# Slot one-hots in 16 bits with tiles innermost in pairs, scaled by ScalarE four tiles at a time

### What does this kernel compute?

```python
def _moe_ref(x, w_gate, w_noise, noise, w1, w2):          # N, D, E, F = 7168, 192, 8, 1024
    noisy_logits = x @ w_gate + np.log1p(np.exp(x @ w_noise)) * noise
    top2 = np.argpartition(-noisy_logits, 2, axis=1)[:, :2]
    top2_w = ...                                          # softmax of the two logits
    for e in range(E):
        for k in range(2):
            mask = top2[:, k] == e
            h = np.maximum(x[mask] @ w1[e], 0.0)
            out[mask] += top2_w[mask, k, None] * (h @ w2[e])
    return out

def _moe2_ref(x, expert_emb, tau, w1, w2):
    logits = normalized(x) @ normalized(expert_emb).T / tau
    expert_idx = np.argmax(logits, axis=1)                # one expert for each token
    gate_w = ...                                          # softmax probability of it
    for e in range(E):
        mask = expert_idx == e
        h = np.maximum(x[mask] @ w1[e], 0.0)
        out[mask] = gate_w[mask, None] * (h @ w2[e])
    return out

def reference(**kwargs):
    attn_out = _attn_ref(...)                             # 7 taps, softmax weights for 8 heads; x is 2 x 3584 x 192
    return _moe2_ref(x=_moe_ref(x=attn_out.reshape(B * S, D), ...), ...)
```

### Which lines change?

The one-hots, the scaled one-hots and the constant they are compared with become bf16, and hold two tiles side by side in the innermost dimension. Eight tiles are made at a time instead of four, in two comparisons (hi first). ScalarE scales four tiles in one instruction, all by the code of the first; a code is an integer placed in the upper 16 bits of a float, so that a doubling adds 128 to it, which is one tile. The four tiles of a quad are summed in four banks, and VectorE joins the banks by a product with 1, 2, 4, 8 and a maximum, and takes the integer out of the bits. For this the rows of `token_rows` are numbered tile by tile (`t * 128 + p`) instead of by token, and mixture 1 works out the token's number for its stores. The gates are finished after the first group of eight tiles instead of after the third group of four.

```diff
-ONEHOTS = 4
+ONEHOTS = 8
+PAIR = 2
+QUAD = 4
+GATES_AT = 1
+CODE_MIN = 71 * 128
...
-        column_no = sb("column_no", [P, P], BF16)
+        column_no = sb("column_no", [P, P, PAIR], BF16)
...
-                hots.append([sb(f"hots{m}_{u}", [P, 2, ONEHOTS, P], kind, routing) for u in range(HOT_BUFS)])
-                hi_rows.append([sb(f"hi_rows{m}_{u}", [P, ONEHOTS, max(HI_COLS)], kind, routing) for u in range(HOT_BUFS)])
+                hots.append([{"lo": sb(f"hots{m}_{u}_lo", [P, pairs, P, PAIR], BF16, routing),
+                              "hi": sb(f"hots{m}_{u}_hi", [P, pairs, HI_COLS[m], PAIR], BF16, routing)} for u in range(HOT_BUFS)])
+                hi_rows.append([sb(f"hi_rows{m}_{u}", [P, pairs, HI_COLS[m], PAIR], BF16, routing) for u in range(HOT_BUFS)])
...
-        token_view = lambda a: a.rearrange("(b p j) d -> b p j d", b=B, p=P)
+        tile_rows = lambda a, t, n: a.rearrange("(t p) d -> p t d", p=P)[:, t:t + n]
...
-                    sp.dma_start(token_view(token_rows[0][k * N:(k + 1) * N])[b, :, jj * GROUP:(jj + 1) * GROUP, 0:D],
-                                 stage[g % 2][:]).then_inc(rows_stored[g % 2], 16)
+                    sp.dma_start(tile_rows(token_rows[0], k * T + g * GROUP, GROUP)[:, :, 0:D], stage[g % 2][:]).then_inc(rows_stored[g % 2], 16)
...
                 for k in range(CHOICES[m]):
-                    for b in range(B):
-                        sp.dma_start(token_view(token_rows[m][k * N:(k + 1) * N])[b, :, :, D:D + 1],
-                                     gate[k][:, b * J:(b + 1) * J].unsqueeze(2), allow_slow_non_contiguous=True).then_inc(gates_stored[m], 16)
+                    sp.dma_start(tile_rows(token_rows[m], k * T, T)[:, :, D:D + 1], gate[k][:].unsqueeze(2),
+                                 allow_slow_non_contiguous=True).then_inc(gates_stored[m], 16)
...
-                sp.dma_start(rows[:, g * GROUP:(g + 1) * GROUP, :],
-                             token_view(token_rows[1][0:N])[b, :, jj * GROUP:(jj + 1) * GROUP, 0:D]).then_inc(x1_in[g], 16)
+                sp.dma_start(rows[:, g * GROUP:(g + 1) * GROUP, :], tile_rows(token_rows[1], g * GROUP, GROUP)[:, :, 0:D]).then_inc(x1_in[g], 16)
...
+            gp.iota(row_code_i[:], [[P, CHOICES[0] * T]], base=CODE_MIN, channel_multiplier=1).then_inc(consts_step, 1)
+            pool.wait_ge(consts_step, 3)
+            gp.tensor_scalar(row_code_i[:], row_code_i[:], 65536.0, None, ALU.mult).then_inc(consts_ready, 1)
...
                 for g in range(n):
+                    pe.wait_ge(hots_ready[m], g + 1)
                     pe.wait_ge(hi_rows_ready[m], g + 1)
+                    lo, hi = hots[m][g % HOT_BUFS]["lo"], hi_rows[m][g % HOT_BUFS]
                     for i in range(ONEHOTS):
-                        ins = mm(banks[:, 2, 0:cols], hots[m][g % HOT_BUFS][:, 1, i, :], hi_rows[m][g % HOT_BUFS][:, i, 0:cols],
-                                 start=g == 0 and i == 0, stop=g == n - 1 and i == ONEHOTS - 1)
+                        pair, j = divmod(i, PAIR)
+                        ins = mm(banks[:, 2 + i % QUAD, 0:cols], lo[:, pair, :, j], hi[:, pair, :, j],
+                                 start=g == 0 and i < QUAD, stop=g == n - 1 and i >= ONEHOTS - QUAD)
                     ins.then_inc(hots_used[m], 1)
...
                 for g in range(CHOICES[m] * T // ONEHOTS):
-                    act.wait_ge(hots_ready[m], g + 1)
+                    act.wait_ge(hi_hots_ready[m], g + 1)
                     if g >= HOT_BUFS:
                         act.wait_ge(hots_used[m], g - HOT_BUFS + 1)
-                    for i in range(ONEHOTS):
-                        t = g * ONEHOTS + i
-                        ins = sc.activation(hi_rows[m][g % HOT_BUFS][:, i, 0:cols],
-                                            hots[m][g % HOT_BUFS][:, 0, i, 0:cols].bitcast(F32), ACT.Copy, scale=row_table[m][:, t:t + 1])
+                    for q in range(ONEHOTS // QUAD):
+                        t = g * ONEHOTS + q * QUAD
+                        of_quad = lambda a: a[:, q * QUAD // PAIR:(q + 1) * QUAD // PAIR].rearrange("p a c i -> p (a c i)")
+                        ins = sc.activation(of_quad(hi_rows[m][g % HOT_BUFS]), of_quad(hots[m][g % HOT_BUFS]["hi"]), ACT.Copy,
+                                            scale=row_code_i[:, t:t + 1].bitcast(F32))
                     ins.then_inc(hi_rows_ready[m], 1)
...
-                    if g == HOT_BUFS:
+                    if g == GATES_AT:
                         finish_gates()
                     tiles = slice(g * ONEHOTS, (g + 1) * ONEHOTS)
-                    if cols == P:
-                        shape = [P, 2, ONEHOTS, P]
-                        v.tensor_tensor(hots[m][g % HOT_BUFS][:], column_no[:].unsqueeze(1).unsqueeze(1).to_broadcast(shape),
-                                        slot_hl[:, :, tiles].unsqueeze(3).to_broadcast(shape), ALU.is_equal).then_inc(hots_ready[m], 1)
-                    else:
-                        for k, width in ((0, cols), (1, P)):
-                            shape = [P, ONEHOTS, width]
-                            ins = v.tensor_tensor(hots[m][g % HOT_BUFS][:, k, :, 0:width], column_no[:, 0:width].unsqueeze(1).to_broadcast(shape),
-                                                  slot_hl[:, k, tiles].unsqueeze(2).to_broadcast(shape), ALU.is_equal)
-                        ins.then_inc(hots_ready[m], 1)
+                    for k, width, done in (("hi", cols, hi_hots_ready), ("lo", P, hots_ready)):
+                        shape = [P, ONEHOTS // PAIR, width, PAIR]
+                        slots = slot_hl[:, int(k == "lo"), tiles].rearrange("p (a i) -> p a i", i=PAIR)
+                        v.tensor_tensor(hots[m][g % HOT_BUFS][k][:], column_no[:, 0:width, :].unsqueeze(1).to_broadcast(shape),
+                                        slots.unsqueeze(2).to_broadcast(shape), ALU.is_equal).then_inc(done[m], 1)
...
-                ids = banks[:, 2, 0:cols]
...
-                v.tensor_scalar(gather_rows[:, 0:cols], row, -1.0, 0.0, ALU.add, ALU.max).then_inc(ids_ready[m], 1)
+                step(v.tensor_tensor(quad_codes[:, 0:cols, :], banks[:, 2:2 + QUAD, 0:cols].rearrange("p i c -> p c i"),
+                                     quad_scale[:].unsqueeze(1).to_broadcast([P, cols, QUAD]), ALU.mult))
+                step(v.tensor_reduce(q["id_bits"], quad_codes[:, 0:cols, :], AX.X, ALU.max))
+                step(v.tensor_scalar(q["id_code"], q["id_bits"].bitcast(I32), 16, None, ALU.logical_shift_right))
+                v.tensor_scalar(gather_rows[:, 0:cols], q["id_code"], float(-CODE_MIN), 0.0, ALU.add, ALU.max).then_inc(ids_ready[m], 1)
```

More of the change, by code:

```diff
@@ L69, in attention_moe_moe @@
     assert B == 2 and S % P == 0 and J % GROUP == 0 and D == P + 64 and F % P == 0 and E % 2 == 0
-    assert LAG == FC % HBANKS and K == 7 and max(HI_COLS) <= P and S <= 1 << 12 and max(MAXB) < 256 and GHALF <= 512 and CHOICES[0] * T < 256
-    assert PAD_ROW > CHOICES[0] * N
+    assert LAG == FC % HBANKS and K == 7 and max(HI_COLS) <= P and CHOICES[0] * T <= P and CHOICES[1] * T % ONEHOTS == 0 and max(MAXB) < 256 and GHALF <= 512 and CHOICES[0] * T < 256
+    assert PAD_ROW > CHOICES[0] * N and CODE_MIN + P * CHOICES[0] * T < 255 * P
     DUMP_ROWS = BLOCK
@@ L94, in attention_moe_moe @@
         expert_rank = sb("expert_rank", [P, E])
-        row_no = sb("row_no", [P, CHOICES[0] * T])
-        signed_row = sb("signed_row", [P, B, J])
+        row_code_i = sb("row_code_i", [P, CHOICES[0] * T], I32)
+        quad_scale = sb("quad_scale", [P, QUAD])
         table_probe = sb("table_probe", [P, 1])
@@ L179, in attention_moe_moe @@
         hots, hi_rows = [], []
-        for m, kind in enumerate((F32, F32R)):
+        for m in range(2):
             with ExitStack() as routing:
-                hots.append([sb(f"hots{m}_{u}", [P, 2, ONEHOTS, P], kind, routing) for u in range(HOT_BUFS)])
-                hi_rows.append([sb(f"hi_rows{m}_{u}", [P, ONEHOTS, max(HI_COLS)], kind, routing) for u in range(HOT_BUFS)])
-        sb("hots_space", [P, HOT_BUFS, 2 * ONEHOTS * P + ONEHOTS * max(HI_COLS)])
-        idf = {n: sb(n, [P, max(HI_COLS)]) for n in ("id_second", "id_pad", "id_row")}
+                pairs = ONEHOTS // PAIR
+                hots.append([{"lo": sb(f"hots{m}_{u}_lo", [P, pairs, P, PAIR], BF16, routing),
+                              "hi": sb(f"hots{m}_{u}_hi", [P, pairs, HI_COLS[m], PAIR], BF16, routing)} for u in range(HOT_BUFS)])
+                hi_rows.append([sb(f"hi_rows{m}_{u}", [P, pairs, HI_COLS[m], PAIR], BF16, routing) for u in range(HOT_BUFS)])
+        sb("hots_space", [P, HOT_BUFS, (P + 2 * max(HI_COLS)) * ONEHOTS // 2])
+        idf = {n: sb(n, [P, max(HI_COLS)]) for n in ("id_second", "id_pad", "id_row", "id_bits")}
+        quad_codes = square[:].rearrange("p i d -> p (i d)")[:, 0:max(HI_COLS) * QUAD].rearrange("p (c i) -> p c i", i=QUAD)
+        idi = {n: sb(n, [P, max(HI_COLS)], I32) for n in ("id_code", "id_tile", "id_part")}
```

(54 more changed lines are left out.)

### What does the profiler show before the change?

The page is one execution under the profiler, slowest core; times in us unless marked ns, Lnnn a source line. Parts: engine busy times, 40 slices in busy tenths (PEclk is TensorE's granted clock), DMA queues, the critical chain, the costliest instruction groups (busy, mean ns, idle before and its releaser), DMA issues.

```text
span 1193.6 us, 28011 instructions
## 1 busy us (share of the span) xinstructions
PE 1092.3 (92%) x7957; PEld 1026.8 (86%) x7957; DVE 749.4 (63%) x1479; ACT 549.7 (46%) x1517; POOL 589.9 (49%) x720
## 2 busy tenths in 40 slices
PE   1889378999999999999999999988589999999997
PEld 0556266999999999999999999954479999999997
DVE  8999696556565555656556565546855665567763
ACT  2122285445454444545445454425444554456553
POOL 5888002555555565655655655520034444444443
PEclk9999689999999999999999999989599999999999
DMA  9999970434334242433425334361231322133511
GB/s 342 151 172 159 150 2 22 96 42 103 41 49 95 40 102 40 79 66 43 103 40 98 45 42 102 40 166 37 1 96 40 100 66 73 40 84 115 147 53 31
DMA packets 105895, 98.77 MB, mean 83 GB/s; under 512 B 30947, under 2 KB 96794, under 8 KB 105580
## 3 DMA queue, kind: packets, MB, share of 16 engines
q1 hardware_dynamic: 76460, 62.08, 24.8%
q0 software_dynamic: 29376, 35.97, 17.7%
HBM read 63.82 MB, written 34.98 MB: 83 GB/s over the span
## 4 chain that ended last, share of the span: by engine, by line
PE 82%; DVE 9%; POOL 2%; DMA 2%; issue 2%; ACT 2%; DVEq 0%; POOLq 0%; ACTq 0%; SPq 0%
PE banks L709 23%; PE banks L711 11%; PE banks L695 9%; PE banks L697 7%; PE banks L701 7%; PE banks L696 7%; PE banks L700 7%; DVE prods L983 3%; PE banks L636 2%; POOL prods L473 2%; PE banks L679 2%; PE banks L680 2%; PE banks L617 2%; PE banks L671 2%; PE banks L599 1%
## 5 line engine op out<-in xcount | busy, mean ns | idle before, releaser
L1163 DVE SCALAR_TENSOR_TENSOR h_lo<-banks,h_hi 128x256 fp32r<-128x256 f32 x736 | 312.0, 424 | 336.0 <-ACT h_hi L886 299.1
L886 ACT ACTIVATE h_hi<-banks 128x256 fp32r<-128x256 f32 x736 | 282.8, 384 | 419.0 <-PE banks L701 388.4
L709 PE MATMUL banks<-w_hl,h_hi 128*128 128x384 f32 x1472 | 465.8, 353 | 0.0
L711 PE MATMUL banks<-w_hl,h_lo 128*128 128x192 f32 x1472 | 367.5, 250 | 0.0
L711 PEld LDWEIGHTS banks<-w_hl,h_lo 128*128 128x128 f32 x1472 | 279.4, 190 | 0.0
L709 PEld LDWEIGHTS banks<-w_hl,h_hi 128*128 128x128 f32 x1472 | 276.6, 188 | 0.2
L485 POOL DMA_INDIRECT x_slots<-token_rows,gather_idx x188 | 187.9, 999 | 111.6 <-POOL gather_idx L478 81.2
L504 POOL DMA_INDIRECT token_rows<-y_slots,store_idx x120 | 194.3, 1619 | 82.6 <-issue 67.0
L695 PE MATMUL banks<-x_hi_a,w_hi 128*128 (+1 forms) x736 | 226.3, 308 | 0.8 <-DVE x_hl_b L1123 0.8
L701 PE MATMUL banks<-x_hl_b,w_lo 128*128 (+1 forms) x736 | 207.2, 281 | 0.0
L696 PE MATMUL banks<-x_hi_a,w_lo 128*128 (+1 forms) x736 | 206.9, 281 | 0.0
(11 more groups left out here) (173 smaller groups left out, 1251.3 us busy)
## 6 DMA issues: line engine op xcount, KB each, us to landing
raw<-in_moe_w SPq DMA_DIRECT2D x17, 768.0 KB
token_rows<-stage SPq DMA_DIRECT2D x28, 384.0 KB, 7.8
raw<-in_moe_w SPq DMA_DIRECT2D x17, 512.0 KB
raw<-in_moe_w SPq DMA_DIRECT2D x34, 256.0 KB
token_rows<-zeros SPq DMA_DIRECT2D x14, 386.0 KB, 10.5
x_halo<-in_x SPq DMA_DIRECT2D x2, 2688.0 KB, 14.9
rows<-token_rows SPq DMA_DIRECT2D x14, 384.0 KB, 6.3
x_slots<-token_rows,gather_idx POOLq DMA_INDIRECT x188
```

The source lines that it names most:

```text
L709: mm(y[:, i, 0:2 * D], h_hi[:, c % HBUFS, t], w2_hl[u][:, c, :, :], start=c == 0, stop=False)
L711: ins = mm(y[:, i, 0:D], h_lo[:, c % HBUFS, t], w2_hl[u][:, c, 0, :], start=False, stop=c == FC - 1)
L886: sc.activation(h_hi[:, c % HBUFS, :], banks[:, c % HBANKS, 0:BLOCK], ACT.Relu).then_inc(h_hi_ready[m], 1)
L1163: v.scalar_tensor_tensor(h_lo[:, c % HBUFS, :], banks[:, c % HBANKS, 0:BLOCK], 0.0, h_hi[:, c % HBUFS, :].bitcast(F32), ALU.max, ALU.subtr ...
```

### What were the times without the change?

| what | us |
| --- | --- |
| median of three runs (lowest, highest) | 1195.8 (1195.5, 1196.04) |
| the profiled execution, and its span | 1195.4, 1193.6 |
| TensorE busy, VectorE, ScalarE, GpSimd | 1092.3 (92%), 749.4 (63%), 549.7 (46%), 589.9 (49%) |
| mixture 0: first comparison of slots starts, gather indices (L1107) start | 150.37, 190.04 |
| mixture 0: gates ready, first store of gates issued | 156.07, 156.08 |
| mixture 1: first comparison of slots starts, gather indices (L1107) start | 844.87, 864.57 |
| mixture 1: last operation on the gates (L1227) starts | 849.05 |
| granted TensorE clock at 150 to 160, 160 to 190, 190 to 200 | 0.64, 1.00, 0.83 |
| granted TensorE clock at 845 to 865, 865 to 875 | 0.50, 0.89 |

### What did the forecast say?

The prediction took the chain of waits where tokens get their slots as the bound, its time to the gather indices counting in full. It summed 1195.8 - 17 (mixture 0) - 7.5 (mixture 1) = 1171.5 us, range 1166 to 1180.

### Did it help?

Change in run time: -1.9%.

The kernel after takes 1173.19 us (median of 8, 1171.86 to 1173.62) against 1195.55 us of the kernel before on the same chip: a ratio of 0.9813, 95% interval 0.9802 to 0.9823, or 22.4 us less. That is 1.9%, clear of the scatter. The profiled execution took 1170.81 us, span 1168.5, a little under the eight timed ones.

What follows compares the result with a forecast made beforehand.

Steps and rivals of the forecast that it cites:

- ScalarE's term: Making of slots: one scaling over a quad, 512 columns, takes about 710 ns; 28 take 20 us instead of 43.
- ScalarE sets the pace: Mixture 0's slots before the change: 112 scalings x 388 ns against 28 VectorE comparisons x 1224 ns, TensorE behind both.
- VectorE's term: Mixture 0's comparisons: 684 ns per 1024 elements (19 us) if all 16-bit, chosen over 1224 ns (34 us).
- The wait that moved: Gate stores: landing near 170 us in mixture 0, before the indices; near 857 us in mixture 1, holding the gather.
- The earlier finish of the gates: Mixture 0's slots: gates done about 3 us earlier, their store landing 13 us after issue.
- The new numbering of the rows: Token rows' new order in DRAM: may cost or give some microseconds.
- The strongest way to slower: Comparisons stay at 1224 ns, longer strides slow row traffic by 4 us, joins lengthen: 1198 us; slower given 2%.
- TensorE's clock: Mixture 0's slots: TensorE may stay at half clock, costing 1 us at most.
- 17 and 7.5 us: Savings forecast up to the gather: 17 us in mixture 0, 7.5 us in mixture 1.
- the join: End of mixture 0's slots: the longer joining of the banks adds 1.5 us.

### Why was the prediction right, and where it was only nearly so?

**The main cause.** The kernel takes 1173.2 us instead of 1195.6 because three engines that all stood at their limit in the making of the slots' row numbers were relieved at the same time. In the kernel before, VectorE, ScalarE and TensorE were busy 9.56, 9.50 and 9.08 of the 10 us from 160 to 170 us (behind the length stand TensorE, its weight loads, VectorE, ScalarE and GpSimd, then the granted clock, the DMA share and GB/s):

```profile
160.00:170.00 10.00, 9.08 (x65) 7.55 (x64) 9.56 (x9) 9.50 (x32) 0.00 (x0) 1.00 1.65 5
```

and the chain of waits went round all three, because three rotating buffers tie them together (the kernel before):

```profile
157.53 0.98 ACT hi_rows L905 x3
158.51 0.04 issue
158.56 1.17 PE banks L671 x8
159.73 0.02 issue
159.75 1.24 DVE hots L1088
```

One comparison, four scalings and four products in a row, with the gaps between them, take 3.78 us; three buffers are under way at once, so four tiles took a third of that, 1.26 us. Each engine by itself would have needed nearly as much. This is what it did without a gap for three buffers, twelve tiles:

```profile
181.27 3.50 PE L671 MATMUL banks<-hi_rows,hots 128*128 128x128 f32 x24 [0.28 <-ACT hi_rows L905]
182.47 3.57 DVE L1088 TENSOR_TENSOR hots<-column_no,slot_hl 128x1024 f32<-128x1024 bf16 x3 [0.22 <-PE banks L671]
183.73 3.62 ACT L905 ACTIVATE hi_rows<-hots,row_no 128x128 f32<-128x128 f32 x12 [0.17 <-DVE hots L1088]
```

That is 1.17 to 1.21 us for four tiles. More buffers alone, which no run tried, could have saved 0.05 us of the 1.26, or some 1.5 us in mixture 0 by this estimate. Now eight tiles take 1.22 us. The stretch from the first comparison to the list of row numbers fell from 39.7 to 21.8 us in mixture 0 and from 19.7 to 10.5 us in mixture 1. Undoing the relief of one engine, with the other two left relieved, gave back about three quarters of the gain or more: with ScalarE scaling tile by tile mixture 0's stretch was 36.5 us and the kernel took 1189.2 us; with one operand of the comparisons in 32 bits it was 35.9 us and 1189.4 us; with every product issued five times, which costs TensorE 0.29 us per tile as the 32-bit product did, it was 39.8 us and 1193.0 us, all against 1195 us before and 1173 after.

**ScalarE's term was right, its role was not.** The prediction took the fixed part of a scaling (about 280 ns) from two sizes and put a quad of 512 columns at 710 ns; it measured 706, and 527 for 288 columns where 520 were forecast. Sizing a longer instruction from two shorter ones of the same line came out here. Its statement that ScalarE sets the pace, with TensorE behind both others, was wrong. It compared counts times mean durations: 112 scalings of 388 ns make 43 us, more than the whole stretch of 39.7 us, since the records overlap (twelve scalings take 3.62 us, or 0.3 us per tile). The busy times stood beside them in the same rows: 33.9 us for TensorE, 33.8 for ScalarE, 33.2 for VectorE. It did no harm because the change relieved all three.

**VectorE's term was right, by an assumption.** No row had an all-16-bit comparison, and the prediction chose the half price, 684 ns for 1024 elements. It measured 685, and 1222 with one 32-bit operand. Beyond the fixed part it is 0.54 ns per element (685 and 444 ns for 1024 and 576) against 1.05 ns before (1224 and 684 ns for 1024 and 512). The Trainium skill, VectorE: DVE Perf Modes, "What auto-detection actually checks", ties the doubled rate to every tensor being 16-bit with adjacent elements; the trace agrees on both sides of the rule. A broadcast input did not stand in the way, with its innermost two elements adjacent: that is what the pairs of tiles are for.

**The wait that moved was seen, but its store was sized too short.** The prediction had the gates in DRAM at about 170 us in mixture 0 (19.6 us after the first comparison), before the indices, and at 857 us in mixture 1 (12.1 us after it), behind them. Measured were 22.8 and 13.2 us, and the store now ends both stretches. In mixture 0 it ended 0.9 us after the list of indices began to be written, which itself came a little sooner than forecast (21.8 us after the first comparison against 22.6). Without mixture 1's store the gather began 2.5 us sooner and the kernel took 1170.9 us. The step that failed is the length of the store: it was taken as 13 and 8.7 us, which are medians over single transfers, while a store is several transfers issued one behind the other. (Even with 13 us the prediction's own terms, 156.08 - 3 + 13, give 166 us and not the 170 it states.) The kernel before shows the whole length already. Its four issues of gates in mixture 0 (least, median and longest duration in ns and the first and last start, then us to landing):

```profile
L382 SPq DMA_DIRECT2D token_rows<-gate x4: 561/2440/6372, 156.1 to 161.7; - x4
DMA to landing us min/median/max: 6.7/13.0/14.4
```

The last starts at 161.7 us and lands 14.4 us later, at 176.1: 20.0 us from the first issue, and in mixture 1 the same working gives 11.2 us. The change left these lengths nearly as they were (20.6 and 10.8 us). Taken from the first issue 3 us earlier, 20.0 us give 173 us, just where the indices were forecast.

The last part of a store is a wait without packets. In mixture 0 after the change the packets end here (12 us from 160 us, in 40 slices of 0.3 us: DMA busy in tenths):

```profile
DMA  9999999999999999999999999695500000000000
```

that is at about 168.5 us, while the wait was released at 171.3, 2.8 us later; in mixture 1 it was 2.3 us. The Trainium skill, DMA: Bandwidth & Descriptors, "Anatomy of one DMA — SWDGE (gpsimd) path", puts most of a transfer's fixed 2 us into the receipt of the last write, which the semaphore has to wait for; it says so of GpSimd's queue, and the trace shows 2.8 and 2.3 us for SyncE's.

**The earlier finish of the gates mattered more than forecast.** The first issue of the store came 2.2 us after the first comparison in mixture 0 instead of 5.7, and 2.4 instead of 4.7 in mixture 1. Since the store ends both stretches now, an issue at the old distance would have put the gathers about 3.5 and 2.3 us later; this is an estimate from the two traces, and no run kept the old place.

**The new numbering of the rows could be left at nothing.** The prediction said that it may cost or give some microseconds and put no term for it into the sum. Put alone into the kernel before, it relieved the DMA engines (share 102.6% to 70.7% in 20 to 130 us, rows landing 4.1 us after issue instead of 7.8) and the time stayed the same (ratio 0.9998, interval 0.9988 to 1.0009), since no one waited for those stores. The strongest way to slower needed this numbering to cost 4 us and the comparisons to keep their price; neither happened.

**TensorE's clock** stayed at 0.50 through most of mixture 0's stretch (1.2 GHz), where the kernel before had 2.4 GHz from 160 us on; TensorE was busy 4.1 of each 5 us there. The prediction had this as possible and worth 1 us at most, and it cost next to nothing: eight products at the half clock take 1.01 us of a group's 1.22, and with the products doubled, which brought the clock to 1.00 at 155 us, the stretch was not shorter but 0.5 us longer.

**The sum.** Forecast were 17 and 7.5 us, measured in the trace 17.1 and 6.7, together 23.8. That the 17 came out so closely is partly luck: the list of indices came 0.8 us sooner than forecast, the store held the gather 0.8 us behind it, and the join took 1.7 us where 1.5 were forecast. In mixture 1 the longer store is the missing 0.8 us. The timed medians differ by 22.4 us. Of the 1.4 us between the two, 0.5 are the stages behind the first copies, which ran that much longer in the trace; the rest is smaller than the scatter of the first comparison's start (148.4 to 150.4 us) and is left unexplained. The forecast of 1171.5 us stood for a gain of 2.0%, measured were 1.9%: if only a gain of 2% were called faster, 95% for it would have been far too sure.

### What carries over to other kernels?

Before pricing a change in a pipeline of engines, look at the busy share of each engine inside the stretch, and not at counts times mean durations, whose records overlap. Where three engines are within 5% of full, each part of a change looks worth little by itself: with any one of the three left as it was, only 2 to 6 of the 22 us remained. When a stretch shrinks by half, list what runs beside it, small scattered stores above all, and time them from the first issue to the release of the waiter, not by the median landing. One operand in 32 bits undid the 16-bit layout completely here (1222 ns against 685), so the shared constants have to change with it.

### What did the hardware show unasked?

More work on TensorE hardly lengthened the stretch: twice the products raised the granted clock from 0.50 to 1.00 within 5 us and lengthened the stretch by 0.5 us, since sixteen products at the full clock take 0.92 us where eight at the half clock took 1.01. Stores of rows (768 bytes each) in which neighbouring rows of DRAM come from neighbouring partitions landed in 4.1 us, where four neighbouring rows from each partition had taken 7.8, with the same bytes and the same number of transfers; why was not tried. And the release of a wait came 2.3 to 2.8 us after the last packet of a store of 4-byte elements to DRAM.
